# Masked attention, low-rank token mix and two MLPs on one core: attention's result kept with its columns on the partitions

### Which function is being tuned?

```python
# q, k, v: (2, 8, 768, 64); centroids: (8, 16, 64); U: (768, 32); V: (32, 768)
q_assign, k_assign = argmax of the cosine of q (of k) with its head's centroids
scores = q @ k.T / 8, and -1e9 where q_assign != k_assign
attn = exp(scores - max); attn = attn / (sum(attn) + 1e-9)
x = (attn @ v), heads side by side: (2, 768, 512)
u = x + (x^T @ U @ V)^T                    # mixes tokens, rank 32
y = u + relu(u @ w_ch1) @ w_ch2            # 512 -> 2048 -> 512
h = relu(y @ w_in)                         # 512 -> 1024
gate = sigmoid(3-tap convolution of h along the tokens)
out = (h * gate) @ w_out
```

### What does the change do?

- `turn_back` is gone. `add_parts` adds v's two products across partitions: ScalarE copies one half's 64 partitions of the product to the other half, and VectorE adds them there, into a tile `unscaled` that holds a pair of heads with columns on partitions.
- The inverse row sums (128 x 6) are turned by one transpose per head (`turn_sums`), copied by ScalarE (`take_sums`), stored to DRAM, and read back spread along rows over 64 partitions (`load_sums`). GpSimd multiplies once per pair of heads, 128 x 768 (`normalize`), instead of six times 128 x 128.
- `x` has columns on partitions. The mix turns it to tokens with transposes (`turn_tokens`), ScalarE copies those to SBUF (`take_tokens`), TensorE multiplies by U (`sum_low`), ScalarE and VectorE split the sums (`high_low`, `low_low`), `mix_back` writes V's product alone, in one slot of two PSUM banks per batch, and VectorE, no longer ScalarE, joins it with x (`join_mix`).

```diff
-        both_parts = [sb(f"both_parts{i}", [P, 2, D]) for i in range(2)]
-        x = sb("x", [P, B, NT, DM])
+        sums_T = sb("sums_T", [NT, P])
+        x = sb("x", [P, B * KT, S])
-        U_turn = sb("U_turn", [P, NT, P + R])
+        U_rows = sb("U_rows", [P, NT, R])
...
+        unscaled, sum_rows = gate, conv_all
+        tokens = [first_tokens[:], qk_scaled[:]]
...
+        TURN_SLOT = (0, 1, 2, 0, 1, 0, 1, 0)
+        def back_slot(i):
+            at = (6 if i < KT else 4) * BANK
+            return psum[:, at:at + 2 * BANK].rearrange("p (a n) -> p a n", a=2)[:, :, 0:HALF]
...
@@ sync, one head @@
+            def load_sums(par):
+                sp.dma_start(sum_rows[head_rows(par), :],
+                             sums_dram[par].rearrange("t n -> (t n)").unsqueeze(0).broadcast_to([D, S])
+                             ).then_inc(sums_back[par], 16)
...
                 sp.wait_ge(clusters_out, h + 1)
                 sp.dma_start(cluster_dram[par], cluster_T[:].bitcast(F32)).then_inc(clusters_stored, 16)
+                if not first:
+                    sp.wait_ge(sums_out, h - 1)
+                    sp.dma_start(sums_dram[par], sums_T[:]).then_inc(sums_stored, 16)
...
+                if not first:
+                    sp.wait_ge(sums_stored, 16 * (h - 1))
+                    sp.sem_inc(passed_sp, 1)
+                    load_sums(par)
@@ gpsimd @@
-                pool.tensor_tensor(x[:, b, 2 * m:2 * m + 2, bass.ds((h - b * H) * D, D)],
-                                   both_parts[(NT // 2 * par + m) % 2][:],
-                                   inv_sum[par][:, 2 * m:2 * m + 2].unsqueeze(2).broadcast_to([P, 2, D]),
-                                   ALU.mult).then_inc(pair_done, 1)
+            def normalize(g):
+                for par in range(2):
+                    pool.wait_ge(sums_back[par], 16 * (g + 1))
+                pool.wait_ge(parts_added, NT * (g + 1))
+                pool.sem_inc(passed_pool, 1)
+                pool.tensor_tensor(x_flat[:, bass.ds(g * S, S)], unscaled[:], sum_rows[:], ALU.mult).then_inc(pair_done, 1)
...
+            def pair_of_heads(g, last=False, first=False):
+                if not first:
+                    normalize(g - 2)
                 choose(2 * g)
-                normalize(g - 1, 0, b, 0)
...
@@ scalar @@
-                nc.scalar.copy(weighted_T[:], bank(pair_bank(par, m), PAIR)).then_inc(weighted_out, 1)
+                nc.scalar.copy(weighted_T[head_rows(par), :], bank(pair_bank(par, m), PAIR)[head_rows(1 - par), :]
+                               ).then_inc(weighted_out, 1)
+            def take_sums(h, par):
+                act.wait_ge(sums_turned, h + 1)
+                if not (isinstance(h, int) and h == 0):
+                    act.wait_ge(sums_stored, 16 * h)
+                at = pair_bank(par, 1) * BANK + P
+                nc.scalar.copy(sums_T[:], psum[0:NT, at:at + P]).then_inc(sums_out, 1)
...
+            def take_tokens(i):
+                act.wait_ge(tokens_turned, i + 1)
+                if i >= 2:
+                    act.wait_ge(low_summed, i - 1)
+                nc.scalar.copy(tokens[i % 2].rearrange("p (a n) -> p a n", a=2), turn_slot(i)).then_inc(tokens_taken, 1)
+            def high_low(i):
+                act.wait_ge(low_summed, i + 1)
                 if i >= 2:
                     act.wait_ge(mix_up, i - 1)
+                for part in (0, 2):
+                    nc.scalar.copy(low_T[i % 2][part * R:(part + 1) * R, :], low_slot(i)).then_inc(low_high, 1)
@@ vector @@
+            def low_low(i):
+                dve.wait_ge(low_high, 2 * i + 2)
+                nc.vector.tensor_tensor(low_T[i % 2][R:2 * R, :], low_slot(i), low_T[i % 2][0:R, :].bitcast(F32),
+                                        ALU.subtract).then_inc(low_split, 1)
+            def join_mix(i):
+                dve.wait_ge(mix_up, i + 1)
+                nc.vector.tensor_tensor(X_row(i // KT, i % KT).rearrange("p (a n) -> p a n", a=2), back_slot(i),
+                                        x[:, i, :].rearrange("p (a n) -> p a n", a=2), ALU.add).then_inc(x_joined, 1)
...
-                nc.vector.tensor_reduce(both_parts[(NT // 2 * par + m) % 2][:], parts, AX.X, ALU.add
-                                        ).then_inc(parts_added, 1)
+                dve.wait_ge(weighted_out, r + 1)
+                if m == 0 and not (isinstance(h, int) and h < 2):
+                    dve.wait_ge(pair_done, g)
+                nc.vector.tensor_tensor(unscaled[rows, m * PAIR:(m + 1) * PAIR], bank(pair_bank(par, m), PAIR)[rows, :],
+                                        weighted_T[rows, :], ALU.add).then_inc(parts_added, 1)
@@ tensor @@
+            def turn_sums(h, par):
+                pe.wait_ge(sums_guarded, 2 * h + 2)
+                pe.wait_ge(parts_added, NT // 2 * h + 2)
+                at = pair_bank(par, 1) * BANK + P
+                nc.tensor.transpose(psum[0:NT, at:at + P], inv_sum[par][:], identity[:]).then_inc(sums_turned, 1)
-            def turn_back(h, par, m):
-                pe.wait_ge(weighted_out, NT // 2 * h + m + 1)
-                for t in range(2):
-                    last = nc.tensor.transpose(bank(pair_bank(par, m))[:, PAIR + t * P:PAIR + (t + 1) * P],
-                                               weighted_T[:, t * P:(t + 1) * P], identity[:])
-                last.then_inc(turned_back, 1)
...
+            def turn_tokens(i):
+                pe.wait_ge(pair_done, i + 1)
...
+                for t in range(NT):
+                    last = nc.tensor.transpose(turn_slot(i)[:, t // HT, t % HT * P:(t % HT + 1) * P],
+                                               x[:, i, t * P:(t + 1) * P], identity[:])
+                last.then_inc(tokens_turned, 1)
+            def sum_low(i):
...
+                pe.wait_ge(tokens_taken, i + 1)
+                for t in range(NT):
+                    last = nc.tensor.matmul(low_slot(i), U_rows[:, t, :], tokens[i % 2][:, t * P:(t + 1) * P],
+                                            start=(t == 0), stop=(t == NT - 1))
+                last.then_inc(low_summed, 1)
             def mix_back(i):
...
+                if i:
+                    pe.wait_ge(x_joined, i)
+                pe.wait_ge(low_split, i + 1)
                 for a in range(2):
+                    last = nc.tensor.matmul(back_slot(i)[:, a, :], low_T[i % 2][:],
+                                            V_parts[:, a * HALF:(a + 1) * HALF], start=True, stop=True)
```

More of the change, by code:

```diff
@@ L250, in build @@
         weighted_out = sem("weighted_out")
-        turned_back = sem("turned_back")
+        sums_turned = sem("sums_turned")
+        sums_out = sem("sums_out")
+        sums_stored = sem("sums_stored")
+        sums_back = pair("sums_back")
         parts_added = sem("parts_added")
@@ L313, in build, with turn_slot, low_slot, head_rows @@
         block = ctx.enter_context(nc.Block())
[L315 to L323, removed]
+        TURN_SLOT = (0, 1, 2, 0, 1, 0, 1, 0)
+        def turn_slot(i):
+            at = TURN_SLOT[i] * 2 * BANK
+            return psum[:, at:at + 2 * BANK].rearrange("p (a n) -> p a n", a=2)[:, :, 0:HALF]
+        def low_slot(i):
+            at = TURN_SLOT[i] * 2 * BANK
+            return psum[0:R, at:at + P]
+        def back_slot(i):
+            at = (6 if i < KT else 4) * BANK
+            return psum[:, at:at + 2 * BANK].rearrange("p (a n) -> p a n", a=2)[:, :, 0:HALF]
+        def head_rows(par):
+            return slice(par * D, (par + 1) * D)
         def first_rows(i):
@@ L525, in _ @@
             load_pair(1)
+            last_sums(NH - 2, 0)
+            last_sums(NH - 1, 1)
             for q in range(1, NQ):
@@ L657, in _ @@
             scale_qk(1, 1)
[L658 to L661, removed]
+            pair_of_heads(1, first=True)
+            with pool.Fori(2, NH // 2 - 1) as g:
+                pair_of_heads(g)
+            pair_of_heads(NH // 2 - 1, last=True)
             def low_A(q, k):
@@ L729, in prepare @@
                         low_A(q, k)
+            normalize(NH // 2 - 2)
             sum_first()
-            for m in range(NT // 2):
-                normalize(NH // 2 - 1, 0, B - 1, m)
             for i in range(len(FIRST_BLOCKS)):
@@ L739, in _ @@
             low_B(0)
-            for m in range(NT // 2):
-                normalize(NH // 2 - 1, 1, B - 1, m)
+            normalize(NH // 2 - 1)
             low_B(1)
@@ L832, in period @@
                         take_weighted(h, par, 2)
+                        if not prep:
+                            take_sums(h, par)
+                    if last and j in (6, 7):
+                        take_tokens(j - 6)
+                    if last and j == 8:
+                        high_low(0)
                     if last and j == 6:
@@ L878, in high_T, with high_act @@
                 nc.scalar.copy(T_block(0, i, j), X_block(b, i, j)).then_inc(T_hi_done, 1)
[L880 to L882 removed]
+            def take_tokens(i):
```

(206 more changed lines are left out.)

60 lines of the change are left out of this document (23 added, 37 removed).

### What did one profiled run look like?

How to read it: one execution, slowest core, us unless ns; L and a number is a source line. 1 busy time by engine, 2 the same in 40 slices (tenths; PEclk the granted TensorE clock), 3 DMA queues, 4 the chain that set the end, 5 groups by cost and what they waited for, 6 DMA issues and landing times.

```text
span 656.6 us, 12957 instructions
## 1 busy us (share of the span) xinstructions
PE 650.6 (99%) x4221; PEld 610.9 (93%) x4221; DVE 466.8 (71%) x820; ACT 418.7 (64%) x885; POOL 285.8 (44%) x339
## 2 busy tenths in 40 slices
PE   8999999999999999999999999999999999999997
PEld 8899999999999999999999999999999999999996
DVE  6899999999999996964444666444443478867655
ACT  7788888888888887754444454355443347556554
POOL 3556666555566433265555555777754100000000
PEclk9899999999999999999999999999999999999999
DMA  5665545455653331012222222212221212222422
GB/s 131 163 178 134 135 126 125 122 139 151 143 148 102 91 103 49 17 49 66 74 76 78 77 64 66 65 65 65 64 65 49 81 38 63 64 64 64 130 65 96
DMA packets 36382, 59.85 MB, mean 91 GB/s; under 512 B 7984, under 2 KB 14608, under 8 KB 36336
## 3 DMA queue, kind: packets, MB, share of 16 engines
q1 hardware_dynamic: 36112, 59.03, 32.9%
q10 hardware_dynamic: 224, 0.23, 0.1%
HBM read 36.72 MB, written 4.62 MB: 63 GB/s over the span
## 4 chain that ended last, share of the span: by engine, by line
PE 97%; DVE 2%; issue 0%; ACT 0%; DVEq 0%
PE psum L1753 20%; PE psum L1723 17%; PE psum L1685 11%; PE psum L1645 10%; PE psum L1611 10%; PE psum L1779 10%; PE psum L1623 10%; PE psum L1586 3%; PE psum L1803 2%; PE psum L1656 2%; PE psum L1566 1%; PE psum L1827 0%; DVE neg_max L1192 0%; PE psum L1598 0%; DVE probs_T_lo L1203 0%
## 5 line engine op out<-in xcount | busy, mean ns | idle before, releaser
L1203 DVE TENSOR_TENSOR probs_T_lo<-psum,probs_T_hi 128x384 fp32r<-128x384 f32 x192 | 97.6, 550 | 4.1 <-ACT probs_T_hi L798 4.0
L1192 DVE TENSOR_REDUCE neg_max<-psum 128x1 f32<-128x768 f32 x96 | 91.4, 953 | 9.6 <-PE psum L1611 6.4
L788 ACT ACTIVATE probs<-psum,neg_max 128x768 f32<-128x768 f32 x96 | 87.6, 913 | 4.3 <-DVE neg_max L1192 3.6
L1623 PE MATMUL psum<-identity,probs 128*128 128x128 f32 x576 | 79.9, 275 | 0.9 <-DVE probs_T_lo L1203 0.9
L1645 PE MATMUL psum<-probs_T_hi,v_parts 128*128 128x256 f32 x288 | 79.3, 305 | 0.0
L710 POOL TENSOR_TENSOR k_B<-rawB,q_B 128x512 fp32r<-128x512 f32 x32 | 41.6, 1301 | 71.0 <-ACT q_B L868 71.0
L1645 PE MATMUL psum<-probs_T_lo,v_parts 128*128 128x256 f32 x288 | 72.3, 280 | 0.0
L1611 PE MATMUL psum<-k_A,q_A 128*128 128x512 f32 x192 | 70.5, 370 | 0.5 <-ACT probs L788 0.5
L1623 PEld LDWEIGHTS psum<-identity,probs 128*128 128x128 f32 x576 | 65.9, 141 | 2.1 <-issue 1.6
L1611 PE MATMUL psum<-k_B,q_B 80*128 80x512 f32 x192 | 61.2, 342 | 0.0
L798 ACT CAST probs_T_hi<-psum 128x384 fp32r<-128x384 f32 x96 | 46.1, 480 | 23.0 <-PE psum L1623 21.9
(11 more groups left out here) (240 smaller groups left out, 1868.9 us busy)
## 6 DMA issues: line engine op xcount, KB each, us to landing
rawB<-in_moe_w_ch SPq DMA_DIRECT2D x32, 256.0 KB, 2.6
k_A<-qk_hi SPq DMA_DIRECT2D x30, 192.0 KB, 4.2
rawA<-in_moe_w_ch SPq DMA_DIRECT2D x16, 256.0 KB, 3.3
qk_raw<-in_moe_w_ch SPq DMA_DIRECT2D x16, 256.0 KB, 3.0
rawA<-in_moe_w_in SPq DMA_DIRECT2D x16, 256.0 KB, 2.7
rawB<-in_moe_w_out SPq DMA_DIRECT2D x16, 256.0 KB, 3.0
qk_raw<-in_q SPq DMA_DIRECT2D x16, 192.0 KB, 3.3
v_raw<-in_v SPq DMA_DIRECT2D x16, 192.0 KB, 2.4
```

The costliest lines, as they stand in the source:

```text
L788: nc.scalar.activation(probs[s][:], psum[:, s * 2 * BANK:s * 2 * BANK + S], ACT.Exp, bias=neg_max[:, i % 4:i % 4 + 1], scale=1.0, accum_ou ...
L1192: nc.vector.tensor_reduce(neg_max[:, i % 4:i % 4 + 1], psum[:, s:s + S], AX.X, ALU.max, negate=True).then_inc(maxed, 1)
L1203: nc.vector.tensor_tensor(lo[:, t0:t1, cols], bank(b, (t1 - t0) * P).rearrange("p (t n) -> p t n", n=P), hi[:, t0:t1, cols].bitcast(F32), ...
L1623: last = nc.tensor.transpose(psum[:, at:at + P], probs[i % 2][:, t * P:(t + 1) * P], identity[:])
```

### What were the times without the change?

| | before |
|---|---|
| median of the runs | 658.28 us |
| the profiled execution: its own time / its span | 658.42 us / 656.6 us |
| TensorE (PE) busy | 650.6 us, 99% |
| VectorE (DVE) busy | 466.8 us, 71% |
| ScalarE (ACT) busy | 418.7 us, 64% |
| GpSimd (POOL) busy | 285.8 us, 44% |
| granted clock of TensorE, mean | 0.997 |
| share of PE in the chain that ended last | 97% |

### What happened to the run time?

Slower: a run takes 2.8% more time than it did.

The changed kernel takes 676.71 us (median of four runs, 674.51 to 677.14), against 658.35 us before: 1.028 times as long, 95% interval 1.027 to 1.030. It is slower by 18.4 us; 653.9 us was forecast, with a range up to 661.5. The profiled execution took 674.51 us with a span of 672.7 us, 16.1 us more than the span before. It was the fastest of the four: the other three, with a mean granted clock of 0.995 to 0.997 instead of 1.000, took 676.5 to 677.1 us, and no trace of them is kept, so the traces account for 16.1 of the 18.4 us.

What follows compares the result with a forecast made beforehand. TensorE was taken to bound the kernel before and after, with VectorE close behind in attention. Attention -6.8 us (8.8 less 2 for waits) and mix +2.4 us sum to -4.4 us: 653.9 us, range 648.5 to 661.5.

Steps and rivals of the forecast that it cites:

- 6.8 us less were forecast: Attention: TensorE drops by 8.8 us, of which 2 us is taken back for waits, leaving 6.8 us.
- 2.4 us were forecast: Mix: 0.3 us more on each of eight steps, for ScalarE's token copy and VectorE's join, 2.4 us.
- The transposes back: Attention: 48 pairs of transposes back removed, each 0.22 us of the chain, 10.6 us in all.
- VectorE keeps its add: Attention: the new add has the old one's 256 elements of a row, 0.416 us before; a stretch can shrink 5% at most.
- The trip of the sums through DRAM: Attention: if late, GpSimd multiplies late and VectorE's next add stalls once per pair of heads, 1.5 us each.
- The sign of the forecast for attention: Attention was to become shorter, by 6.8 us.
- the transpose of the sums: Attention: 16 transposes of the sums added on TensorE, 0.11 us each, 1.8 us.
- In the mix TensorE has about as much as before: Mix: crossing took 15.0 us; 48 transposes and 96 passes over U at 0.11 us each make 15.8 us.
- each of eight steps takes 0.3 us more: Mix: each step goes through ScalarE's token copy (0.80 us) and VectorE's join (0.95 us); 2.4 us more in all.
- the wait for the join and its only slot that was forecast: Mix: VectorE's join (0.95 us) holds the only slot for V's product; part of the 0.3 us per step.
- The strongest way to end slower: Attention: late sums stall VectorE's next add, 1.5 us for six pairs, total +4.6, 662.9 us; slower overall given 0.19.

### Why was the prediction wrong?

The kernel became slower, by 18.4 us, for two reasons: attention gave back more than it should have gained (6.7 us longer, where 6.8 us less were forecast), and the mix with its hand-over to the MLP became 10.6 us longer, where 2.4 us were forecast. Attention is counted from the first weighing to the last, the mix from there to the first down product. In attention the loss has two causes: VectorE's adds on partitions 64 to 127 lost their overlap with their neighbours (5.1 us came back with the adds moved), and GpSimd's late multiplication held up VectorE's `is_best` (4.4 us came back without the wait).

- *The transposes back are worth 10.6 us, less 2 us of waits on a nearly full VectorE.* Right in kind. The kernel before without its 96 transposes back, and nothing else changed, took 649.8 us instead of 658.4, 8.6 us less, and its attention was 6.3 us shorter by the trace. VectorE, busy for 38.1 of 40 us, went up to 38.7 us, and TensorE stayed busy throughout.
- *VectorE keeps its add, for the new one has rows of the same length and takes as long.* This is the step of attention that failed. The duration was right, 0.415 us against 0.416. But in the odd heads the add works on partitions 64 to 127, and VectorE no longer overlaps it with its neighbours: three boundaries went from a start 0.08 us early to 0.03 us late, which with slightly longer instructions is 0.37 us for each add of an odd head (the last head aside, where other work stands between). With those adds on partitions 0 to 63 the kernel fell by 5.1 us. The Trainium skill, "VectorE: DVE Perf Modes", in its section "Two Vector instructions with no wait between them", gives as a model that an instruction begins only when all earlier ones have finished if an input starts in another group of 32 partitions than the last read of the same memory, or its output in another than the last write. The trace agrees: the add and the two instructions behind it are held, and in the heads whose adds lie on partitions 0 to 63 none of the three is.
- *The trip of the sums through DRAM is off the path; if it comes back late, the next add stalls on its tile.* Late it was, by 1.9 to 2.3 us of GpSimd's time in each pair, but the add didn't stall on the tile (0.5 us idle before 32 of them). The delay pushed a multiplication of 1.83 us over VectorE's `is_best`, which reads two SBUF tiles and ended only after it: 1.0 to 1.4 us instead of 0.35. With the wait taken off that path the kernel fell by 4.4 us. The Trainium skill, "SBUF — State Buffer", section "SBUF: two separate sides", calls the port pair of VectorE and GpSimd an exclusive lock, which an instruction of VectorE with two SBUF inputs needs as well when the one of GpSimd reads SBUF. The trace agrees: six of six `is_best` ended 0.21 to 0.22 us after the multiplication, and instructions that read PSUM weren't stretched: the row maximum kept 0.95 us beside the same multiplication, the low parts 1.02 us for two beside another GpSimd product of 1.83 us.
- With both taken away the kernel took 665.8 us, and attention was 2.4 us shorter than before the change, where 6.8 us were forecast. The sign of the forecast for attention was right without these two. Of the 4.4 us that are missing, the traces place 3.6: the removal alone shortened attention by 6.3 us, not 8.6 (10.6 less 2), and in twelve of the sixteen heads the transpose of the sums took TensorE 0.23 us from its start to the next instruction's, not 0.11, about 3.1 us in all instead of 1.8. The other 0.8 us stay open.
- *In the mix TensorE has about as much as before, and each of eight steps takes 0.3 us more for the copies and the join.* This is the term that was mis-sized: 10.6 us instead of 2.4. TensorE's own step grew from 2.11 to 2.64 us, 0.53 us each, 4.2 us for eight. The forecast set 15.8 us of pieces of the chain against 15.0 us of busy time of the crossing, which includes the matmuls' pipeline; by the chain's pieces the crossing was 8 x 1.64, 13.1 us, and the transposes and passes over U that came for it are 8 x 2.09, 16.7 us (the 12 instructions over U take 1.43 us, 1.32 was reckoned). V's product, which the sum left out, takes 0.55 us of the chain, 0.36 before, and the turn of the low sums that went was 0.11. Work also moved out of the last head: before, two crossings of 1.63 us ran inside it, now twelve transposes, 0.66 us for six, which leaves 2 us for later.
- The forecast priced the copies and the join in every step, but didn't look at who waits at the mix's end. The first tile of the MLP and the first down product waited for results that stood in VectorE's queue behind later steps; with those put ahead in VectorE's order the kernel fell by 3.9 us. By the trace TensorE stands idle for 4.5 us of the 10.6: 1.1 us ahead of V's product in one step, which is the wait for the join and its only slot that was forecast, 1.2 ahead of the first tile, and 2.2 ahead of the first down product, of which 1.1 are a subtraction that waited for a GpSimd product as `is_best` did. The other 6.1 us are TensorE's longer steps (4.2) and the moved work (2). These are read from the traces; only the waits at the mix's end were tested cleanly. A run with one sixth of the work over U took 1.7 us less, within the spread of the runs, and lost part of its gain to a lower granted clock.
- *The strongest way to end slower*, 662.9 us through late sums, named the right wait and a wrong victim, and had neither the partitions nor the mix in it.

### What carries over to other kernels?

Read the starts as well as the lengths: on an engine that is nearly full, an instruction of the same length can cost more because it no longer overlaps with its neighbours, here 0.37 us for an add of 0.43. Compare like with like: a group's busy time, which includes the pipeline, is no measure for a sum of pieces of the chain. Before an elementwise operation is made longer on GpSimd, look at which instructions with two SBUF inputs VectorE will run beside it, and at what the GpSimd operation waits for. Where a stage hands over to the next, follow each first consumer back through the queue of its producer: 3.9 us lay in the order of a few lines.

### What did the runs show of the hardware?

- VectorE overlapped consecutive instructions that waited for nothing by 0.07 to 0.09 us as long as they worked on partitions from 0 on; an add on partitions 64 to 127 took away the overlap at its own start and at the starts of the two instructions after it.
- An `is_best` that began 0.6 us after a GpSimd multiplication of 1.83 us ended 0.2 us after it, as did five others that began 0.8 to 1.1 us after theirs; a subtraction of 0.96 us beside a GpSimd product ended 0.82 us after it. They waited rather than ran slower. GpSimd took 1.83 us for a product of two tiles and 1.47 us for one of a tile with itself.
- TensorE's granted clock fell to 0.50, 1.2 GHz of 2.4, in the run with one pass over U, after a stretch in which it was busy 5.59 of 8 us, and stayed there over one in which it was busy 3.18 of 4; 24 products that take 4.40 us took 6.04 there.
